# Second network of a fused kernel: normalised rows turned by VectorE and moved through DRAM, expanding products three tiles ahead

## The edit

- VectorE turns the normalised rows of tiles 0 to 21 in 32x32 blocks (`vector.transpose`). ScalarE writes the rows in an order by quarters into separate buffers for it (`ln_rows`).
- The sync queue stores the turned rows, 512 KB a tile, to `ln_turned` in DRAM, and loads them back with four DMAs, one for each 32 partitions, so that features lie on partitions. ScalarE and VectorE make `lnT_hi` and `lnT_lo` from the loaded tile in SBUF.
- Tiles 22 and 23 are still transposed by TensorE.
- TensorE's step is now the hidden product of tile t + 3 and the output of tile t; the inputs of the hidden products are split one tile earlier. The order in the steps of ScalarE, VectorE and GpSimd follows.

```diff
PEELED, LOOPED = 5, 16
+TURNED = NT - 2
...
+        relu, relu2 = relus[:, 0], relus[:, 1]
         x2T_flat = x2T[:].rearrange("p k n -> p (k n)")
...
         soft = [attn[:].rearrange("p h c -> p (h c)"), xT_flat[:, 0:F2]]
+        ln_rows = [decay[:].rearrange("p a q n -> p (a q n)"), relus[:].rearrange("p a n -> p (a n)")]
+        lnT_raw = [x[:].rearrange("p k n -> p (k n)")[:, 0:F2].bitcast(F32) for x in (xT_hi, xT_lo)]
+        def by_quarter(x):
+            return x.rearrange("p (b f n) -> p f b n", b=BLOCKS, f=FT2)
+        def by_feature(x):
+            return x.rearrange("p (f b n) -> p f b n", b=BLOCKS, f=FT2)
         lnT_hi = [g_hi[:].rearrange("p a n -> p (a n)"), win_hi[:, KT * F2:(KT + 1) * F2]]
...
+        ln_turned = nc.dram_tensor("ln_turned", (NT, P, BLOCKS, FT2 * BLOCK), F32, kind="Internal").ap()
         x_heads = nc.dram_tensor("x_heads", (NT, 2, SUBS, D, C), F32, kind="Internal").ap()
...
         ln_params, ln_done = sem("ln_params"), sem("ln_done")
+        turned, turned_stored, lnT_raw_free = sem("turned"), sem("turned_stored"), sem("lnT_raw_free")
+        lnT_loaded = [sem(f"lnT_loaded{i}") for i in range(2)]
         lnT_done, lnT_hi_done, lnT_lo_done = sem("lnT_done"), sem("lnT_hi_done"), sem("lnT_lo_done")
...
                 sp.dma_start(out[bass.ds(t, 1)].rearrange("a p n -> (a p) n"), rkv[:, par, 0]).then_inc(stored[par], 16)
-            with sp.Fori(0, NT // 2) as i:
-                for par in range(2):
-                    store(i * 2 + par, par)
+            def turn(t, par):
+                sp.wait_ge(turned, t + 1)
+                sp.dma_start(ln_turned[bass.ds(t, 1)].rearrange("a p b n -> (a p) b n"),
+                             raw2[:, par].rearrange("p (b n) -> p b n", b=BLOCKS)).then_inc(turned_stored, 16)
+                if isinstance(t, int) and t < 2:
+                    sp.wait_ge(h_done, NB * FT1)
+                else:
+                    sp.wait_ge(lnT_lo_done, t - 1)
+                sp.sem_inc(lnT_raw_free, 1)
+                sp.wait_ge(turned_stored, (t + 1) * 16)
+                quarters = ln_turned[bass.ds(t, 1)].rearrange("o (a j) b n -> (o b) j a n", j=BLOCK)
+                for b in range(BLOCKS):
+                    sp.dma_start(lnT_raw[par][b * BLOCK:(b + 1) * BLOCK].rearrange("j (a n) -> j a n", a=BLOCKS),
+                                 quarters[b]).then_inc(lnT_loaded[par], 16)
+            def step(t, par):
+                if in_range(t, 0, TURNED - 1):
+                    turn(t, par)
+                if in_range(t, 2, NT + 1):
+                    store(t - 2, par)
+            steps(sp, step)
             for par in range(2):
...
                     power(t, par)
-                if in_range(t + 2, 0, NT - 1):
-                    xs_lo(t + 2, par)
+                if in_range(t + 3, 0, NT - 1):
+                    xs_lo(t + 3, 1 - par)
             xs_lo(0, 0)
             xs_lo(1, 1)
+            xs_lo(2, 0)
             pool.wait_ge(x2_bank_free, KT * (NB + 1))
...
                         exponent(0, 0)
+                        xs_hi(2, 0)
                 if attention:
...
                 act.wait_ge(max_done, t + 1)
-                if not (isinstance(t, int) and t < 2):
-                    act.wait_ge(lnT_done, t - 1)
                 nc.scalar.activation(soft[par], h2(par), ACT.Exp, bias=neg_max[:, par:par + 1],
                                      accum_out=esum[:, par:par + 1]).then_inc(exp_done, 1)
+            def hi(t, par):
+                if in_range(t, 0, TURNED - 1):
+                    act.wait_ge(lnT_loaded[par], (t // 2 + 1) * 64 if isinstance(t, int) else (t - par) * 32 + 64)
+                    source, to = by_quarter(lnT_raw[par]), by_feature(lnT_hi[par])
+                else:
+                    act.wait_ge(lnT_done, t - TURNED + 1)
+                    source, to = lnT_psum, lnT_hi[par]
+                if not (isinstance(t, int) and t < 2):
+                    act.wait_ge(out_done, t - 1)
+                nc.scalar.activation(to, source, ACT.Copy).then_inc(lnT_hi_done, 1)
+            def copy_out(t, par):
+                act.wait_ge(out_done, t + 1)
+                if not (isinstance(t, int) and t < 2):
+                    act.wait_ge(stored[par], 16 * (t // 2) if isinstance(t, int) else (t - par) * 8)
+                nc.scalar.activation(rkv[:, par, 0], ps[:, OUT_BANKS[par], 0:DM], ACT.Copy).then_inc(out_copied, 1)
             def step(t, par):
-                if in_range(t, 1, NT):
-                    act.wait_ge(lnT_done, t)
-                    if not (isinstance(t, int) and t < 3):
-                        act.wait_ge(out_done, t - 2)
-                    nc.scalar.activation(lnT_hi[1 - par], lnT_psum, ACT.Copy).then_inc(lnT_hi_done, 1)
-                if in_range(t + 2, 0, NT - 1):
-                    xs_hi(t + 2, par)
-                if in_range(t, 2, NT + 1):
-                    act.wait_ge(out_done, t - 1)
-                    if not (isinstance(t, int) and t < 4):
-                        act.wait_ge(stored[par], 16 * (t // 2 - 1) if isinstance(t, int) else (t - par - 2) * 8)
-                    nc.scalar.activation(rkv[:, par, 0], ps[:, OUT_BANKS[par], 0:DM], ACT.Copy).then_inc(out_copied, 1)
+                if isinstance(t, int) and t == NT - 1:
+                    hi(t - 1, 1 - par)
                 if in_range(t, 0, NT - 1):
                     act.wait_ge(ln_params, t + 1)
-                    nc.scalar.activation(soft[par], soft[par], ACT.Identity, bias=ln_bias[:, par:par + 1],
+                    rows, to = soft[par], soft[par]
+                    if in_range(t, 0, TURNED - 1):
+                        if not (isinstance(t, int) and t < 2):
+                            act.wait_ge(turned, t - 1)
+                        rows, to = by_feature(rows), by_quarter(ln_rows[par])
+                    nc.scalar.activation(to, rows, ACT.Identity, bias=ln_bias[:, par:par + 1],
                                          scale=ln_scale[:, par:par + 1]).then_inc(ln_done, 1)
                 if in_range(t + 1, 0, NT - 1):
                     exponent(t + 1, 1 - par)
+                if in_range(t + 3, 0, NT - 1):
+                    xs_hi(t + 3, 1 - par)
+                if isinstance(t, int) and t == NT - 2:
+                    hi(t - 1, 1 - par)
+                if in_range(t, 2, NT + 1):
+                    copy_out(t - 2, par)
+                if in_range(t, 1, NT - 3):
+                    hi(t - 1, 1 - par)
+                if isinstance(t, int) and t == NT - 1:
+                    hi(NT - 1, par)
...
+            def lo(t, par):
+                dve.wait_ge(lnT_hi_done, t + 1)
+                if in_range(t, 0, TURNED - 1):
+                    nc.vector.tensor_tensor(by_feature(lnT_lo[par]), by_quarter(lnT_raw[par]),
+                                            by_feature(f32(lnT_hi[par])), ALU.subtract).then_inc(lnT_lo_done, 1)
+                else:
+                    nc.vector.tensor_tensor(lnT_lo[par], lnT_psum, f32(lnT_hi[par]), ALU.subtract).then_inc(lnT_lo_done, 1)
             def step(t, par):
...
                         var_ready, 1)
-                if in_range(t, 1, NT):
-                    dve.wait_ge(lnT_hi_done, t)
-                    nc.vector.tensor_tensor(lnT_lo[1 - par], lnT_psum, f32(lnT_hi[1 - par]), ALU.subtract).then_inc(lnT_lo_done, 1)
+                if in_range(t, 2, NT - 1):
+                    lo(t - 2, par)
                 if in_range(t, 0, NT - 1):
...
                     maximum(t + 1, 1 - par)
+                if in_range(t, 0, TURNED - 1):
+                    dve.wait_ge(ln_done, t + 1)
+                    if not (isinstance(t, int) and t < 2):
+                        dve.wait_ge(turned_stored, (t - 1) * 16)
+                    nc.vector.transpose(raw2[:, par], ln_rows[par]).then_inc(turned, 1)
+                if in_range(t + 1, 0, NT - 1):
                     times_h(t + 1, 1 - par)
+                if isinstance(t, int) and t == NT - 1:
+                    lo(NT - 2, 1 - par)
+                    lo(NT - 1, par)
...
                 pe.wait_ge(ln_done, t + 1)
-                if isinstance(t, int) and t == 0:
-                    pe.wait_ge(x2_bank_free, KT * (NB + 1))
-                else:
+                if t > TURNED:
                     pe.wait_ge(lnT_lo_done, t)
                 for f in range(FT2):
                     last = nc.tensor.transpose(ps[:, LN_BANK + f // 4, (f % 4) * P:(f % 4 + 1) * P],
                                                soft[par][:, f * P:(f + 1) * P], ident[:])
                 last.then_inc(lnT_done, 1)
-            def output(t, par):
+            def output_hi(t, par):
                 pe.wait_ge(lnT_hi_done, t + 1)
                 if isinstance(t, int) and t == 0:
                     pe.wait_ge(w2_lo_done, len(W2_CHUNKS))
+                    pe.wait_ge(x2_bank_free, KT * (NB + 1))
                 if not (isinstance(t, int) and t < 2):
...
```

(34 more changed lines are left out.)

## The computation

```python
def _moe2_ref(x, w_in, w_out, g_ln):          # x: 3072 x 384, d_ff = 1024
    h = x @ w_in
    h_max = np.max(h, axis=-1, keepdims=True)
    e = np.exp(h - h_max)
    sm = e / (np.sum(e, axis=-1, keepdims=True) + 1e-09)
    solu = h * sm
    mu = np.mean(solu, axis=-1, keepdims=True)
    var = np.mean((solu - mu) ** 2, axis=-1, keepdims=True)
    ln = (solu - mu) / np.sqrt(var + 1e-06) * g_ln
    return (ln @ w_out).astype(np.float32)

def reference(**kwargs):
    attn_out = _attn_ref(...)                  # decayed linear attention, 4 x 8 x 768 x 48
    x = attn_out.transpose(0, 2, 1, 3).reshape(3072, 384)
    x = _moe_ref(x=x, ...)                     # (relu(x @ w_in) ** 2) @ w_out, d_ff = 2048
    return _moe2_ref(x=x, ...)
```

## Where the time went without the edit

| what | value |
|---|---|
| time, median of 3 runs | 716.16 us (716.13 to 717.88) |
| the profiled execution: its own time, its span | 716.41 us, 714.4 us |
| TensorE matmuls busy (PE) | 704.1 us, 99% |
| VectorE busy (DVE) | 427.2 us, 60% |
| ScalarE busy (ACT) | 278.6 us, 39% |
| GpSimd busy (POOL) | 177.9 us, 25% |
| from 640 to 690 us: PE, DVE, ACT busy | 50.00, 33.56, 23.25 us |
| granted TensorE clock | 1.00 in the windows of the second network |

### Profiler output for the unedited kernel

The page is one execution under the profiler, slowest core; times in us unless marked ns, Lnnn a source line. Parts: engine busy times, 40 slices in busy tenths (PEclk is TensorE's granted clock), DMA queues, the critical chain, the costliest instruction groups (busy, mean ns, idle before and its releaser), DMA issues.

```text
span 714.4 us, 12892 instructions
## 1 busy us (share of the span) xinstructions
PE 704.1 (99%) x4806; PEld 597.5 (84%) x4806; DVE 427.2 (60%) x698; ACT 278.6 (39%) x442; POOL 177.9 (25%) x157
## 2 busy tenths in 40 slices
PE   8989999999999999999999999999999999999997
PEld 6778888888888888888888888887999999999997
DVE  6587776455535644465544443476866666667763
ACT  3444444223332324232423342354444444444443
POOL 8743442143303440332222010000111111111110
PEclk9999999999999999999999999999999999999999
DMA  8725552233203430224123020130000000000000
GB/s 201 218 80 148 163 126 74 58 94 83 78 0 102 117 89 0 77 77 105 49 67 89 23 82 1 29 89 1 11 23 23 22 22 22 22 22 22 22 23 33
DMA packets 46385, 46.29 MB, mean 65 GB/s; under 512 B 4112, under 2 KB 41104, under 8 KB 46352
## 3 DMA queue, kind: packets, MB, share of 16 engines
q1 hardware_dynamic: 44480, 40.91, 21.1%
q10 hardware_dynamic: 1872, 4.92, 2.5%
HBM read 37.16 MB, written 8.65 MB: 64 GB/s over the span
## 4 chain that ended last, share of the span: by engine, by line
PE 93%; DVE 3%; ACT 1%; SPq 1%; DMA 1%; POOL 1%; issue 0%; POOLq 0%
PE ps L879 17%; PE ps L881 16%; PE ps L880 16%; PE ps L1021 13%; PE ps L1067 9%; PE ps L1071 5%; PE ps L1054 3%; PE ps L956 3%; PE ps L896 2%; PE ps L961 2%; PE ps L874 1%; PE ps L871 1%; PE ps L870 1%; PE ps L921 1%; DMA x2T<-rk 1%; PE ps L886 1%
## 5 line engine op out<-in xcount | busy, mean ns | idle before, releaser
L750 DVE SCALAR_TENSOR_TENSOR ps<-ps,relu 128x512 f32<-128x512 f32 x96 | 67.1, 699 | 173.8 <-ACT relu L551 173.8
L551 ACT ACTIVATE relu<-ps 128x512 f32<-128x512 f32 x96 | 57.4, 598 | 259.6 <-PE ps L881 253.1
L879 PE MATMUL ps<-xT_hi,win_hi 128*128 128x512 f32 x270 | 105.1, 389 | 1.0 <-DVE attn L696 1.0
L880 PE MATMUL ps<-xT_lo,win_hi 128*128 128x512 f32 x270 | 105.0, 389 | 0.0
L881 PE MATMUL ps<-xT_hi,win_lo 128*128 128x512 f32 x270 | 105.0, 389 | 0.0
L879 PE MATMUL ps<-g_hi,wout_hi 128*128 128x512 f32 x252 | 100.5, 399 | 0.0
L881 PE MATMUL ps<-g_hi,wout_lo 128*128 128x512 f32 x252 | 98.2, 390 | 0.0
L880 PE MATMUL ps<-g_lo,wout_hi 128*128 128x512 f32 x252 | 98.1, 389 | 0.0
L1021 PE MATMUL ps<-win_hi,xs 128*128 128x512 f32 x288 | 83.0, 396 | 0.0
L433 POOL TENSOR_TENSOR rkT<-rkT,decay 112x1024 f32<-112x1024 f32 x20 | 54.9, 2747 | 95.0 <-DMA rkT<-rk 95.0
L467 POOL TENSOR_TENSOR rstd<-var,minus_half 128x1 f32<-128x1 f32 x24 | 13.2, 551 | 238.3 <-DVE var L809 238.3
(11 more groups left out here) (154 smaller groups left out, 1174.6 us busy)
## 6 DMA issues: line engine op xcount, KB each, us to landing
rkT<-rk SPq DMA_DIRECT2D x44, 192.0 KB, 3.4
rkv<-tok SPq DMA_DIRECT2D x20, 288.0 KB, 3.9
rkv<-tok SPq DMA_DIRECT2D x40, 144.0 KB, 3.7
out<-rkv SPq DMA_DIRECT2D x24, 192.0 KB, 1.9
x_heads<-y_heads SPq DMA_DIRECT2D x40, 96.0 KB, 2.9
xT<-x_heads SPq DMA_DIRECT2D x20, 192.0 KB, 2.5
x2T<-w_in ACTq DMA_DIRECT2D x6, 384.0 KB, 3.3
x2T<-w_out ACTq DMA_DIRECT2D x6, 384.0 KB, 3.3
```

The lines of the kernel that those rows point to most:

```text
L551: nc.scalar.activation(relu[:], ps[:, HB0 + f % 2], ACT.Relu).then_inc(relu_done, 1)
L750: nc.vector.scalar_tensor_tensor(out=square, in0=square, scalar=0.0, in1=relu[:], op0=ALU.max, op1=ALU.mult).then_inc(square_done, 1)
L879: nc.tensor.matmul(out_ap, w_hi, x_hi, start=first, stop=False)
L880: nc.tensor.matmul(out_ap, w_hi, x_lo, start=False, stop=False)
```

## Forecast, written ahead of the run

TensorE was taken to bound the second network, with VectorE just under it. 716.2 - 17.4 + 4.2 - 1.0 = 702 us, plus 1 us for jitter, gave 703 us, 8 times in 10 between 698 and 715.

## Timing with the edit

The kernel now needs 2.6% less time.

| | before | after |
|---|---|---|
| time, median | 716.35 us (716.13 to 717.88, 4 runs) | 697.76 us (697.28 to 698.07, 4 runs) |
| profiled execution: its time, its span | 716.41 us, 714.4 us | 697.85 us, 696.0 us |
| PE, DVE, ACT, POOL busy | 704.1, 427.2, 278.6, 177.9 us | 684.4, 452.0, 277.9, 198.4 us |

The ratio after to before is 0.9739, with a 95% interval of 0.9727 to 0.9751. The kernel is 18.6 us faster.

A forecast was written before the change was run, and what follows sets the result against it.

The forecast's parts named there:

- The main cause: Second network: TensorE sets the pace; without transposes of 22 of 24 tiles its tile falls from 9.17 to about 8.38 us.
- the way through DRAM: A store and loads of 512 KB each per tile, 9 us for both, hidden in steady state but not at the start.
- the small operations: Term of VectorE's tile in the second network: 1.05 us of about 8.1 us.
- the parameters: Term of VectorE's tile in the second network: 0.65 us of about 8.1 us.
- The rival for a slower kernel: VectorE's fp32 32x32 transpose at half rate, about 2.4 us: its tile 9.3 us, about 723 us total; slower given 0.12.
- transposes removed: TensorE in the second network: 22 tiles at 0.79 us each, 17.4 us less.
- new wait at the start: TensorE stalls after hidden products 2 and 3 until tile 0's high part is ready: 4.2 us more.
- old waits removed: TensorE's old 1.01 us wait for the first transposes disappears: 1.0 us less.
- allowance for jitter: 1 us added because VectorE has only 0.3 us of slack per tile.

## Looking back

### Why the prediction was right in mechanism and too cautious in size

**The main cause, confirmed.** The kernel went from 716.35 to 697.76 us because TensorE, busy in 99% of the span, no longer transposes 22 of 24 tiles; one tile fell from 9.17 to 8.31 us. With seven of the eight squares of each tile left out and everything else as before, the kernel took 698.37 us, while the new order and look-ahead with TensorE's transposes kept took 719.16 us. The look-ahead brings no time itself. That it is needed is argued, not shown, as no run turned the rows in the old order: the turn (1.25 us), the way through DRAM (7.5 us) and the high part (1.06 us) take 9.8 us, longer than a tile of 8.31 us.

**VectorE, confirmed, with some luck.** I had summed its tile to about 8.1 us with 1.2 us for the turn, just under TensorE's. The turn took 1.25 us. With the turn done twice on each tile the kernel took 722.74 us and VectorE 9.35 us a tile, 1.28 us of it for the second turn, so a tile with one turn takes 8.07 us. The luck is that the sum had no term for the 0.44 us that VectorE waits for GpSimd's power in each tile; the small operations and the parameters took about 0.5 us less than I had set down. The rival for a slower kernel, a turn of 2.4 us, did not occur. The Trainium skill, page "VectorE: DVE Perf Modes", section "The three transpose paths", says that VectorE transposes 32x32 blocks only, into SBUF, so that a grid of blocks turned one by one remains; this kernel agrees, as it needs four loads from DRAM to put the blocks in place.

**The steps that missed** are four terms of the sum behind the 703 us, all on the same side:

| term | predicted | measured |
|---|---|---|
| transposes removed | 17.4 us (0.79 us a tile) | 19.1 us (0.87 us a tile) |
| new wait at the start | 4.2 us | 2.6 us |
| old waits removed | 1.0 us | 2.1 us |
| allowance for jitter | 1 us | none seen: TensorE busy in all of 530 to 670 us |

- The price of the transposes was counted from the first transpose to the next hidden matmul. The first two matmuls behind them are about 0.08 us late (0.54 us instead of 0.46 us to the start of the next pair), which I had booked with the hidden matmuls. With the new order kept and the transposes moved in front of the low part of the output, those matmuls took 0.11 us more and the hidden ones 0.07 us less.
- The way through DRAM was taken as two transfers of 4.6 us each, from a 512 KB load of weights. It took 7.5 us: 2.6 us for the store and 4.8 us for four loads of 128 KB, issued within 2.55 us and overlapping. A way that short sets almost nothing of the wait any more: with the way through DRAM taken out and the new order kept, TensorE still had 2.54 us without a product at the start (1.75 us of wait and 0.79 us of transposes), because ScalarE came to the first high part only behind the exponentials of the next tiles and the split of the inputs. Only about 0.2 us of the 2.6 us are due to the way through DRAM.
- TensorE's wait of 1.1 us for the high part of the last tile was not in the sum; it went as well.

Together they are 5.4 us. The distance from 703 us to 697.76 us is 5.2 us, as the sum began at 716.2 us and the kernel before took 716.35 us. The range was wrong too: most of the doubt was placed above 703 us, for VectorE's thin slack, and only 5 us below, though the terms of the sum were themselves uncertain by that much.

### What to carry to other kernels

Where an engine is busy for the whole stage, price an operation on it by the distance from start to start including the neighbour behind it, and moving it elsewhere is worth that price times its count. Then check that each engine that takes over stays under the new pace, here by 0.24 us of 8.31 us for VectorE, and that a detour is covered by look-ahead. Look-ahead has a price of its own at the start, here 2.6 us, most of which stays when the detour is left out. What counts for the steady part of a detour is the chain of waited transfers on its queue, not the bytes: a second store of 512 KB a tile that nothing waited for on the way to the loads left the kernel at 698.21 us, and one in the chain made it 712.33 us.

### What the runs showed of the hardware

- GpSimd's power on 128x1 took 0.55 to 0.56 us in all 24 tiles before, while VectorE's subtraction read one operand from PSUM. After, with both operands of the subtraction in SBUF, it took 1.46 us at the median and ended 0.4 us behind the subtraction (606.02 + 1.46 against 605.86 + 1.22); VectorE then waited 0.44 us for it. The subtraction itself stayed at 1.22 us. The Trainium skill, page "SBUF — State Buffer", section "Who interferes with whom", says that a VectorE instruction with two SBUF inputs contends with a GpSimd instruction that reads SBUF, and that the order of issue decides which one is blocked. The trace agrees, as the subtraction began 0.16 us earlier and was not slowed. Two other runs single this out. With the new order kept and TensorE transposing every tile, the subtraction read PSUM and began 0.13 to 0.17 us ahead as well, and the power took 0.55 us in all 22 of these tiles:

```profile
600.32 1.22 DVE L849 TENSOR_TENSOR g_lo<-ps,g_hi 128x1024 fp32r<-128x1024 f32 x1
600.49 0.55 POOL L501 TENSOR_TENSOR rstd<-var,minus_half 128x1 f32<-128x1 f32 x1 [1.91 <-DVE var L864]
```

  With each turned tile stored twice in a row before its loads, both operands lay in SBUF, but the power was over before the subtraction began in 21 of the 22 tiles: it took 0.55 us in those and 1.46 us in the one where the subtraction began first.
- A wait of TensorE of 2.56 us left its granted clock at 1.00 (2.4 GHz), and so did one of 2.99 us in the kernel that turned each tile twice. In the kernel that stored each turned tile twice in a row, a wait of 5.28 us was followed by a granted clock of 0.50 (1.2 GHz) for about 3.9 us more, and a wait of 3.77 us by matmuls at half the pace for about 3.1 us.
- Eight transposes of 128x128 fp32 took TensorE 0.79 us (0.87 us with the delay of the matmuls behind them), while VectorE's turn of the same 128x1024 elements took 1.25 us. The change pays only because VectorE had the time free.
